# Attention two heads at a time: fp32 scores on the two halves of the partitions, a joint tile for the last 64 queries, and probabilities times v in two query groups

## The chip, the cores and the metric

One core of a Trainium2 chip runs the whole program in one launch. The metric is device time in microseconds (us). Times come from three plain runs; one more execution was taken with the hardware profiler, and its span, chain and rows are what the sections below quote.

## The reference

Three stages follow each other. Shapes: attention with batch 2, 8 heads, 576 positions, head dimension 64; then 1152 tokens of width 512.

```python
scores = scale * np.matmul(q, k.transpose(0, 1, 3, 2))
cum = np.cumsum(np.log(np.clip(f, 0.0001, 1.0)), axis=-1)
decay = cum[:, :, :, None] - cum[:, :, None, :]
scores = np.where(causal, -1000000000.0, scores + decay)
attn = np.exp(scores - np.max(scores, axis=-1, keepdims=True))
attn = attn / (np.sum(attn, axis=-1, keepdims=True) + 1e-09)
x = np.matmul(attn, v)                      # -> (B*S, H*D) = (1152, 512)

logits = x @ w_gate                         # 8 experts, one per token, at most 288 tokens each
h = np.maximum(disp[e] @ w1[e], 0.0)        # 512 -> 1024
y = gate_w * (h @ w2[e])                    # 1024 -> 512, tokens over the capacity give 0

h = y @ w_in                                # 512 -> 2048
g = np.where(h >= 1, h, np.where(h <= -1, 0.0, (h + 1) ** 2 / 4))
return g @ w_out                            # 2048 -> 512
```

## The kernel before

The program is written engine by engine; each engine's instructions stand in the order of the code, and semaphores join them. The change concerns the attention stage, about the first 190 us, and a few lines of the routing that follows.

**Attention.** There are 16 heads, taken one after another. A head has five tiles of queries (`NT`), the first of 64 queries and the others of 128 (`Q0`, `QN`, lines 43 to 45); tile t has as many keys as positions up to its end, `W[t]`: 64, 192, 320, 448, 576. A *step* n is one tile of one head, 80 steps in all. Loads are made by pairs of heads: q and k of two heads lie side by side in the columns of `qk_nat`, so that one transpose gives q (or k) of both heads, head 0 on partitions 0 to 63 and head 1 on 64 to 127 of `qk_t`.

What happens to a step, by engine:

- TensorE, `score` (L444): q times k in fp32 over 64 partitions, half of the array (L455), then the causal mask as a bf16 product with the identity over the whole array (L458). Scores of successive steps rotate over three PSUM banks.
- VectorE, `maximum` (L810): adds the decay, writes the result to `sc` and its minimum per row (the scores are negated) to `nmax`.
- ScalarE, `exponent` (L665): exp with the row sum.
- TensorE, `probs_t` (L467): transposes the probabilities, one transpose per block of keys (L474), t+1 in step t.
- ScalarE `probs_hi` (L674) and VectorE `probs_lo` (L824): the transposed probabilities leave PSUM as two rounded halves, high and low, whose sum is the fp32 value.

Per head there are also: `times_v` (L477), 16 matmuls of probabilities times v over the two halves; its copy on VectorE (`copy_output`, L838); `output` (L495), which transposes back and gives the router's products at once (five fp32 products of 72 columns); `normalize` (L850) with the inverted sums; and the cut of v into high and low halves on ScalarE and VectorE (`cut_v_hi`, `cut_v_lo`, L683 and L831). Per pair there are ten transposes for q and k (`transposed`, L433, L439). `times_v`, `output` and the transposes of q and k share banks 6 and 7, in turn, by `banks67_free` (L428).

TensorE's order is a loop over n, which holds no plan but this:

```python
518            for n in range(STEPS + 5):
520                if n < 3:
521                    spin(4, 5)
522                if n + 2 < STEPS:
523                    score(n + 2)
524                if 1 <= n <= STEPS:
525                    probs_t(n - 1)
526                if t == 1 and h // 2 + 1 < PAIRS:
527                    transposed(h // 2 + 1, h % 2)
528                if t == 3 and h >= 1:
529                    times_v(h - 1)
530                if t == 4 and h >= 1:
531                    output(h - 1)
```

`spin` (L461) issues filler matmuls (128 x 512, bf16, operands of ones) whose results are not used. They stand in the start, four in each of the first 15 calls of `probs_t` (L471), at the end of the attention and in the routing. The loops of VectorE (L857) and ScalarE (L693) are written in the same manner.

**Weights.** The expert weights come in chunks of 1 MB through three stage buffers (`load_chunk`, L218) and are cut into high and low halves of a slot (`cut_hi` L254, `cut_lo` L263), two instructions per chunk on each engine. `EARLY` (L272) puts eight such halves, four chunks, into the attention's steps.

**Routing.** After the last head VectorE works out the experts and each token's place, with one product of TensorE in between (L537 to L543), behind 24 fillers (L534). GpSimd scatters the rows to memory (L389), SyncE reads them back in sorted order (L339), and TensorE, which has 104 fillers in the meantime (L555), transposes them for expert 0. Then the experts follow and the dense stage, three fp32r products for each fp32 one.

## Time and profile before

| | us |
|---|---|
| median of three runs | 643.51 (642.74 to 643.65) |
| the profiled execution, its time | 643.43 |
| the profiled execution, its span | 641.0 |
| TensorE busy | 624.9 (97%) |
| TensorE weight loads busy | 528.1 (82%) |
| VectorE busy | 344.1 (54%) |
| ScalarE busy | 297.7 (46%) |
| GpSimd busy | 43.2 (7%) |
| TensorE's mean granted clock | 0.995 of full speed |

The time is taken around the execution and the span from the first to the last instruction, so 2.4 us lie around the span. Busy time of TensorE is that of its matmul records; a record lasts longer than it holds the array, since matmuls overlap, so the chain of waits, which counts from start to start, is the better measure of what each piece takes. An engine is called idle when it does not execute, whatever it waits for.

### The profile page before, as it was taken

How to read it: one execution, taken by the hardware profiler on the slowest of the kernel's cores; microseconds unless marked ns; L12 is line 12 of the kernel's file. 1: busy time of each engine (PE TensorE's matmuls, PEld its weight loads, DVE VectorE, ACT ScalarE, POOL GpSimd, SP SyncE). 2: the span in 40 equal slices, each digit the busy share in tenths (PEclk: the TensorE clock that was granted, in tenths of full speed). 3: DMA queues.
4: the chain of work that ended last, by engine and by line, in shares of the span. 5: the costliest groups of instructions: out<-in, count | busy, mean ns of one | idle time of the engine just before them, and what ended most of it. 6: DMA issues, size and time to landing. Idle time of an engine off the chain costs nothing.

```text
span 641.0 us, 9891 instructions
## 1 busy us (share of the span) xinstructions
PE 624.9 (97%) x3868; PEld 528.1 (82%) x3868; DVE 344.1 (54%) x689; ACT 297.7 (46%) x594; POOL 43.2 (7%) x59
## 2 busy tenths in 40 slices
PE   8999999999999999999999999999999999999993
PEld 3567677676664599999999999998999999999992
DVE  3456777766663134745756558478633433334332
ACT  3545666766521133644734646476533333333330
POOL 8000000000004205000000000000000010001001
PEclk9999999999999999999999999999999999999998
DMA  6830353127002603455256254554200010001001
GB/s 144 281 90 4 93 148 91 45 64 252 1 2 92 207 1 131 137 193 198 97 173 222 102 197 153 177 198 131 66 1 0 2 51 0 1 1 49 1 0 49
DMA packets 51565, 61.59 MB, mean 96 GB/s; under 512 B 30752, under 2 KB 30752, under 8 KB 51520
## 3 DMA queue, kind: packets, MB, share of 16 engines
q1 hardware_dynamic: 49552, 56.20, 27.6%
q0 software_dynamic: 1968, 4.77, 2.1%
q8 instruction: 30, 0.49, 0.3%
q14 instruction: 15, 0.12, 0.1%
HBM read 56.19 MB, written 4.77 MB: 95 GB/s over the span
## 4 chain that ended last, share of the span: by engine, by line
PE 95%; DVE 2%; issue 1%; ACT 1%; POOL 0%; DVEq 0%; ACTq 0%
PE ps L563 11%; PE ps L564 11%; PE ps L565 11%; PE ps L464 9%; PE ps L455 8%; PE ps L637 5%; PE ps L638 5%; PE ps L639 5%; PE ps L620 5%; PE ps L622 5%; PE ps L621 5%; PE ps L489 5%; PE ps L474 4%; PE ps L504 3%; PE ps L458 2%; PE ps L439 1%
## 5 line engine op out<-in xcount | busy, mean ns | idle before, releaser
L268 DVE TENSOR_TENSOR slot<-stage,slot 128x1024 fp32r<-128x1024 f32 x80 | 95.4, 1220 | 21.1 <-ACT slot L261 21.1
L261 ACT ACTIVATE slot<-stage 128x1024 fp32r<-128x1024 f32 x80 | 81.4, 1051 | 4.6 <-DMA stage<-in_moe_w_in_dram 2.6
L778 ACT ACTIVATE act_t<-ps,half 128x384 f32<-128x384 f32 x48 | 27.9, 582 | 115.1 <-PE ps L622 115.1
L1027 DVE SCALAR_TENSOR_TENSOR act_t<-act_t 128x384 f32<-128x384 f32 x48 | 26.8, 559 | 98.9 <-ACT act_t L778 98.9
L563 PE MATMUL ps<-xe,slot 128*128 128x288 f32 x256 | 75.8, 296 | 0.3 <-DVE xe L979 0.3
L564 PE MATMUL ps<-xe,slot 128*128 128x288 f32 x256 | 75.6, 295 | 0.0
L564 PE MATMUL ps<-hid,slot 128*128 128x288 f32 x256 | 75.6, 295 | 0.0
L565 PE MATMUL ps<-xe,slot 128*128 128x288 f32 x256 | 75.3, 294 | 0.0
L565 PE MATMUL ps<-hid,slot 128*128 128x288 f32 x256 | 75.3, 294 | 0.0
L563 PE MATMUL ps<-hid,slot 128*128 128x288 f32 x256 | 75.2, 294 | 0.0
L753 ACT ACTIVATE hid<-ps 128x288 fp32r<-128x288 f32 x64 | 26.4, 412 | 99.7 <-PE ps L565 99.0
L464 PE MATMUL ps<-ones_b 128*128 128x512 bf16 x260 | 62.5, 387 | 3.1 <-DVE ones_b L797 3.1
L620 PE MATMUL ps<-y_t,slot 128*128 128x384 f32 x192 | 64.8, 338 | 0.0
L622 PE MATMUL ps<-y_t,slot 128*128 128x384 f32 x192 | 64.6, 336 | 0.0
L621 PE MATMUL ps<-y_t,slot 128*128 128x384 f32 x192 | 64.4, 335 | 0.0
L455 PE MATMUL ps<-qk_t 64*64 64x64 f32 (+2 forms) x192 | 63.5, 424 | 0.7 <-DVE nmax L820 0.7
L671 ACT ACTIVATE sc<-sc,nmax 64x64 f32<-64x64 f32 (+4 forms) x80 | 44.7, 558 | 36.4 <-DVE nmax L820 36.1
L971 DVE SCALAR_TENSOR_TENSOR hid<-ps,hid 128x288 fp32r<-128x288 f32 x64 | 29.0, 454 | 60.5 <-ACT hid L753 60.5
L637 PE MATMUL ps<-slot,g_t 128*128 128x512 f32 x144 | 56.7, 394 | 1.9 <-DVE g_t L1035 1.9
L820 DVE CUSTOM_DVE_ANT_0 sc<-ps,cb 64x64 f32<-64x64 f32 (+4 forms) x80 | 38.7, 484 | 35.0 <-PE ps L474 27.0
L638 PE MATMUL ps<-slot,g_t 128*128 128x512 f32 x144 | 56.6, 393 | 0.0
L639 PE MATMUL ps<-slot,g_t 128*128 128x512 f32 x144 | 56.0, 389 | 0.0
(129 smaller groups left out, 1136.7 us busy)
## 6 DMA issues: line engine op xcount, KB each, us to landing
stage<-in_moe_w_dram SPq DMA_DIRECT2D x32, 1024.0 KB, 5.2
cb<-c_scratch SPq DMA_DIRECT2D x16, 288.0 KB, 3.8
x_sorted<-x_scratch SPq DMA_DIRECT2D x9, 258.0 KB, 4.5
qk_nat<-in_q_dram SPq DMA_DIRECT2D x16, 128.0 KB, 2.9
qk_nat<-in_k_dram SPq DMA_DIRECT2D x16, 128.0 KB, 2.9
v_nat<-in_v_dram SPq DMA_DIRECT2D x16, 128.0 KB, 3.4
stage<-in_moe_w_in_dram SPq DMA_DIRECT2D x2, 1024.0 KB, 5.8
stage<-in_moe_w_out_dram SPq DMA_DIRECT2D x2, 1024.0 KB, 5.3
```

What stands on the lines that cost most here:

```text
L268: nc.vector.tensor_tensor(s[:, 1, at], stages[stage_of(g)[0]][:, at], s[:, 0, at].bitcast(F32), ALU.subtract).then_inc(w_lo, 1)
L455: mm(ps[0:QN[t], base + a:base + b], lhs, qk_t[rows, p % 2, 1, a:b], start=True, stop=bool(cut) and a == 0)
L464: mm(bank(b).rearrange("p (r c) -> p r c", r=4), ones_b[:], ones_b[:].unsqueeze(1).to_broadcast([P, 4, P]), start=True, stop=True)
L563: mm(bank(b, CAP), hi, x[:, 0], start=first, stop=False)
L564: mm(bank(b, CAP), lo, x[:, 0], start=False, stop=False)
L565: return mm(bank(b, CAP), hi, x[:, 1], start=False, stop=last)
L620: mm(bank(j % 2, TC), hi, y_t[:, 0, kk, TC * c:TC * c + TC], start=(kk == 0), stop=False)
L621: mm(bank(j % 2, TC), hi, y_t[:, 1, kk, TC * c:TC * c + TC], start=False, stop=False)
L622: last = mm(bank(j % 2, TC), lo, y_t[:, 0, kk, TC * c:TC * c + TC], start=False, stop=(kk == KD - 1))
L637: mm(b, gh, hi, start=(j == 0), stop=False)
L638: mm(b, gh, lo, start=False, stop=False)
L639: last = mm(b, gl, hi, start=False, stop=(j == NJ - 1))
```

## The change

Two heads are taken together.

- Queries are now cut into four tiles of 128 and a last one of 64 (`Q0`, `QN`); a step n is one tile of *both* heads, 40 steps, and a pair has nine *units* (`UNITS`): two for each of the tiles 0 to 3, one for the last.
- Tiles 0 to 3: the scores of head 0 use partitions 0 to 63, those of head 1 partitions 64 to 127, issued one behind the other into banks 0 and 1, then two masks. Widths are 128, 256, 384 and 512.
- The last tile is joint: the 64 queries of head 0 and the 64 of head 1 form 128 rows. q for it is laid out with zeros (`q_nat`, `QT` columns of `q_t`), so that one product over all 128 partitions gives head 0's scores in rows 0 to 63 and head 1's in rows 64 to 127. The decay has a third, joint piece (`cb[:, :, 2]`), and the row sum of head 1's half is moved by a product of one column into `rinv` (`output`, `invert_sums`).
- Scores have no rotation of banks any more: score n waits for the maxima of step n-1. Transposed probabilities rotate over banks 2, 3 and 4.
- Probabilities times v are done in two groups of queries, the first 256 (four matmuls per head) and the other 320 (ten per head), with a copy of each: VectorE's `copy_first`, ScalarE's `copy_second`.
- The cut of v goes to GpSimd, both heads in one copy and one subtraction.
- The fillers in `probs_t` are gone, and there are 12 instead of 24 and 98 instead of 104 in the routing.
- One weight slot less fits beside the attention: six early half cuts instead of eight; chunk 3 is cut after the routing, and chunk 6 is loaded behind the sorted rows.

The core of the diff:

```diff
-Q0 = [0, 64, 192, 320, 448]
-QN = [64, 128, 128, 128, 128]
+Q0 = [0, 128, 256, 384, 512]
+QN = [128, 128, 128, 128, 64]
+UNITS = 2 * NT - 1
+QT = 4 * P + 2 * D
+G1, G2 = 2 * P, S - 2 * P
...
-        EARLY = {6 + 7 * i: (i // 2, i % 2) for i in range(8)}
+        EARLY = {n: (i // 2, i % 2) for i, n in enumerate([9, 14, 19, 24, 29, 34])}
...
                 for hh in range(2):
                     sp.dma_start(cb[:, p % 2, hh, :], c_dram[2 * p + hh:2 * p + hh + 1, :].partition_broadcast(P)
                                  ).then_inc(c_in[p % 2], 16)
+                for hh in range(2):
+                    sp.dma_start(cb[64 * hh:64 * hh + 64, p % 2, 2, :],
+                                 c_dram[2 * p + hh:2 * p + hh + 1, :].partition_broadcast(64)).then_inc(c_in[p % 2], 16)
...
+            for p in range(PAIRS):
+                pool.wait_ge(v_in[p % 2], 48 * (p // 2 + 1))
+                if p >= 2:
+                    pool.wait_ge(pv_ps, 4 * (p - 1))
+                nat = v_nat[:, p % 2].rearrange("p t h d -> p h t d")
+                g.tensor_copy(vs[:, p % 2, :, :, 0, :], nat).then_inc(v_hi, 1)
+                pool.wait_ge(v_hi, p + 1)
+                g.tensor_tensor(vs[:, p % 2, :, :, 1, :], nat, vs[:, p % 2, :, :, 0, :].bitcast(F32), ALU.subtract).then_inc(v_lo, 1)
...
+            def score(n):
+                p, t = divmod(n, NT)
+                if t == 0:
+                    pe.wait_ge(qk_sb, 2 * p + 2)
+                if n >= 1:
+                    pe.wait_ge(maxed, units_to(n - 1))
+                qs = slice(Q0[t], Q0[t] + P)
+                if t < LAST:
+                    for hd in range(2):
+                        r = slice(64 * hd, 64 * hd + 64)
+                        mm(bank(hd, W[t]), q_t[r, p % 2, qs], k_t[r, p % 2, 0:W[t]], start=True, stop=False)
+                    for hd in range(2):
+                        last = mm(bank(hd, P, Q0[t]), ident_b[:], mask_b[:], start=False, stop=True)
+                else:
+                    mm(bank(0), q_t[:, p % 2, qs], k_t[:, p % 2, 0:Q0[t]], start=True, stop=True)
+                    mm(bank(1, D), q_t[:, p % 2, qs], k_t[:, p % 2, Q0[t]:S], start=True, stop=False)
+                    last = mm(bank(1, D), ident_b[:], mask4_b[:], start=False, stop=True)
+                last.then_inc(scores, 1)
...
+            def times_v_first(p, hd, b):
+
+                pe.wait_ge(pt_lo, UNITS * p + 3 + hd)
+                pe.wait_ge(v_lo, p + 1)
+                for part in range(2):
+                    for j in range(2):
+                        last = mm(bank(b, G1 - P * j, P * j), vs[:, p % 2, hd, j].rearrange("p x d -> p (x d)"),
+                                  pt1[:, hd, part, j, P * j:G1], start=(part == 0 and j == 0), stop=(part == 1 and j == 1))
+                last.then_inc(pv_ps, 1)
...
             score(0)
             score(1)
+            for n in range(STEPS + 1):
+                p, t = divmod(n, NT)
                 if n < 3:
                     spin(4, 5)
+                if n >= 1:
+                    probs_t(n - 1)
+                more = p + 1 < PAIRS
+                if t == 0 and more:
+                    pe.wait_ge(qk_in[(p + 1) % 2], 112 * ((p + 1) // 2 + 1))
...
+                    transposed(p + 1, 0)
+                if t == 1:
+                    if p >= 1:
+                        times_v_second(p - 1, 0, 5)
+                    if more:
+                        pe.wait_ge(qk_sb, 2 * (p + 1) + 1)
+                        transposed(p + 1, 1)
+                if t == 2 and p >= 1:
...
+                    times_v_second(p - 1, 1, 6)
+                if t == 3:
+                    if p >= 1:
...
+                        output(p - 1, 0, 7)
+                        pe.wait_ge(o2_sb, 2 * p - 1)
+                    times_v_first(p, 0, 5)
+                if t == 4:
+                    if p >= 1:
+                        output(p - 1, 1, 6)
+                        pe.wait_ge(xl_sb, 2 * p - 1)
...
+                    times_v_first(p, 1, 7)
+                if n + 2 < STEPS:
+                    score(n + 2)
...
-            spin(104, 3)
+            spin(98, 3)
```

How the instructions stand, at three places. First TensorE in the middle of the loop, from a score of 320 keys on (L455 scores, L458 the mask, L474 transposes of probabilities, L439 those of q and k). Before:

```order
L455 MATMUL ps<-qk_t 128x320 [waits maxed]
L458 MATMUL ps<-mask_b,ident_b 128x128
L474 MATMUL ps<-ident,sc 64x128 [waits exped,pt_lo]
L474 MATMUL ps<-ident,sc 128x128 x4
L455 MATMUL ps<-qk_t 128x448 [waits maxed]
L458 MATMUL ps<-mask_b,ident_b 128x128
L474 MATMUL ps<-ident,sc 64x128 [waits exped,pt_lo]
L439 MATMUL ps<-ident,qk_nat 128x128 [waits xl_sb,qk_in0]
L439 MATMUL ps<-ident,qk_nat 128x128 x4
L455 MATMUL ps<-qk_t 128x448 [waits maxed]
L455 MATMUL ps<-qk_t 128x128
L458 MATMUL ps<-mask_b,ident_b 128x128
```

Now, from the k transposes of a tile-1 step on (L482 transposes of q and k, L495 the scores of a head, L497 the masks, L513 transposes of probabilities, L532 the second group of times v):

```order
L482 MATMUL ps<-ident,k_nat 128x128 [waits qk_sb]
L482 MATMUL ps<-ident,k_nat 128x128 x4
L495 MATMUL ps<-k_t,q_t 128x512 [waits maxed]
L495 MATMUL ps<-k_t,q_t 128x512
L497 MATMUL ps<-mask_b,ident_b 128x128 x2
L513 MATMUL ps<-ident,sc 128x128 [waits pt_lo,exped]
L513 MATMUL ps<-ident,sc 128x128
L513 MATMUL ps<-ident,sc 128x128 [waits pt_lo,exped]
L513 MATMUL ps<-ident,sc 128x128
L532 MATMUL ps<-pt,vs 128x320 [waits pt_lo,qk_sb]
L532 MATMUL ps<-pt,vs 128x320 x2
```

Scores of two heads now stand next to each other, each with its mask behind both, and a score comes last in its step instead of first.

Second, VectorE in the middle of the loop (the pair of ISA rows is one maximum with its row result, `pt` the low half of the probabilities). Before:

```order
L820 ISA sc,nmax<-ps,cb 128x448 [waits pt_ps,scores]
L820 ISA nmax 128x1
L827 TENSOR_TENSOR pt<-ps,pt 128x64 [waits pt_hi]
L820 ISA sc,nmax<-ps,cb 128x576 [waits pt_ps,scores]
L820 ISA nmax 128x1
L827 TENSOR_TENSOR pt<-ps,pt 128x2x128 [waits pt_hi]
L842 COPY ot<-ps 128x576 [waits ox_ps,pv_ps]
```

Now:

```order
L913 ISA sc,nmax<-ps,cb 128x512 [waits pt_ps,scores]
L913 ISA nmax 128x1
L913 ISA sc,nmax<-ps,cb 128x512 [waits pt_ps,scores]
L913 ISA nmax 128x1
L919 TENSOR_TENSOR pt<-ps,pt 128x2x128 [waits pt_hi] x2
L913 ISA sc,nmax<-ps,cb 128x576 [waits pt_ps,scores]
L913 ISA nmax 128x1
L919 TENSOR_TENSOR pt<-ps,pt 128x3x128 [waits pt_hi] x2
L929 TENSOR_SCALAR rinv<-rowsum 128x10 [waits exped]
L933 TENSOR_SCALAR rinv<-ps 64x1 [waits ox_ps,sum_ps,r_inv]
L935 RECIPROCAL rinv<-rinv 128x10 [waits r_inv]
L940 TENSOR_TENSOR xl<-ps,rinv 128x360 [waits r_inv,ox_ps]
```

Two maxima stand together, and the inversion of the sums, which waits for an output product of TensorE, stands in the same queue ahead of the next maxima.

Third, TensorE in the start, from score 0 on (L464 and L475 are fillers). Before:

```order
L455 MATMUL ps<-qk_t 128x448 [waits maxed]
L458 MATMUL ps<-mask_b,ident_b 128x128
L464 MATMUL ps<-ones_b 128x512 x4
L474 MATMUL ps<-ident,sc 64x128 [waits exped]
L439 MATMUL ps<-ident,qk_nat 128x128 [waits qk_sb,qk_in1]
L439 MATMUL ps<-ident,qk_nat 128x128 x4
```

Now:

```order
L495 MATMUL ps<-k_t,q_t 128x256 [waits maxed]
L495 MATMUL ps<-k_t,q_t 128x256
L497 MATMUL ps<-mask_b,ident_b 128x128 x2
L475 MATMUL ps<-ones_b 128x512 x4
L482 MATMUL ps<-ident,q_nat 128x128 [waits qk_sb,qk_in1]
L482 MATMUL ps<-ident,q_nat 128x128 x4
L495 MATMUL ps<-k_t,q_t 128x384 [waits maxed]
```

The transposes of pair 1's q, which wait for that pair's loads, came after the fourth score; now they stand in front of the third.

## Rows read from the trace of the kernel before

**Rows 1.** The page, busy time, share of the span and instructions
```profile
PE 624.9 (97%) x3868; PEld 528.1 (82%) x3868; DVE 344.1 (54%) x689; ACT 297.7 (46%) x594; POOL 43.2 (7%) x59
```
**Rows 2.** Busy time by engine in ten heads, then clock, DMA share, GB/s
```profile
64.14:163.93 99.79, 99.11 (x631) 70.84 (x631) 71.76 (x207) 66.25 (x177) 0.00 (x0) 1.00 0.39 111
```
**Rows 3.** Chain of waits, start, us on the chain, what, in 46 to 58 us
```profile
46.49 0.26 PE ps L455 x2
...
48.20 1.89 PE ps L489 x16
50.08 0.52 PE ps L455 x2
50.60 0.16 PE ps L458
50.76 0.86 PE ps L464 x4
51.62 0.44 PE ps L474 x4
52.06 1.31 PE ps L504 x10
53.37 0.73 PE ps L455 x2
...
55.68 0.95 PE ps L455 x2
...
56.89 0.55 PE ps L439 x5
57.44 1.17 PE ps L455 x4
```
**Rows 4.** Timeline of the weight loads of a 576-key score
```profile
97.34 0.29 PEld L455 LDWEIGHTS ps<-qk_t 64*128 64x128 f32 x2 [0.17 <-issue]
97.83 0.19 PEld L455 LDWEIGHTS ps<-qk_t 64*128 64x128 f32 x1 [0.19 <-issue]
```
**Rows 5.** Groups of instructions, 60 to 180 us: busy us, mean ns, idle before
```profile
L820 DVE CUSTOM_DVE_ANT_0 sc<-ps,cb 128x576 f32<-128x576 f32 x12 | 9.1, 755 | 6.5 <-PE ps L474 6.5
L820 DVE CUSTOM_DVE_ANT_0 sc<-ps,cb 128x320 f32<-128x320 f32 x12 | 5.9, 489 | 5.1 <-PE ps L474 5.1
L827 DVE TENSOR_TENSOR pt<-ps,pt 128x640 fp32r<-128x640 f32 x12 | 9.9, 824 | 1.1
L835 DVE TENSOR_TENSOR vs<-v_nat,vs 128x320 fp32r<-128x320 f32 x12 | 5.8, 480 | 0.0
L268 DVE TENSOR_TENSOR slot<-stage,slot 128x1024 fp32r<-128x1024 f32 x6 | 7.3, 1209 | 0.8 <-ACT slot L261 0.8
L679 ACT ACTIVATE pt<-ps 128x640 fp32r<-128x640 f32 x12 | 8.4, 703 | 11.9 <-PE ps L474 11.8
```
**Rows 6.** The start: timeline, DMA issues, DMA share by 1 us up to 40
```profile
7.69 0.81 SPq L312 DMA_DIRECT2D cb<-c_scratch  x2
11.02 1.16 SPq L297 DMA_DIRECT2D qk_nat<-in_k_dram  x2
11.60 0.33 PE L455 MATMUL ps<-qk_t 64*64 64x64 f32 x2
12.43 1.27 POOL L373 COPY rg<-ident 64x512 f32<-64x512 f32 x2
12.47 0.22 DVE L820 CUSTOM_DVE_ANT_0 sc<-ps,cb 64x64 f32<-64x64 f32 x1 [6.54 <-DMA cb<-c_scratch]
qk_nat<-in_q_dram SPq DMA_DIRECT2D x6, 128.0 KB, 4.0
DMA  0116785005999999479999999999945000000000
```
**Rows 7.** The end of the attention: the chain, VectorE's timeline in the routing
```profile
188.50 5.18 PE ps L464 x24
194.30 0.17 DVE L930 TENSOR_SCALAR small<-ps 128x8 f32<-128x8 f32 x1 [1.76 <-PE ps L542]
```

More of the change, by code:

```diff
@@ L95, in program @@
         pad = sb("pad", [P, 2 * CH - NG * 2 * TC - 3 * DM])
-        slots = [sb(f"slot{i}", [P, 2, CH], F32R) for i in range(4)]
+        slots = [sb(f"slot{i}", [P, 2, CH], F32R) for i in range(3)]
         early = ExitStack()
@@ L339, in _ @@
                 sp.dma_start(x_sorted[:, t, :], x_dram[t * P:t * P + P, :]).then_inc(xs_in[t], 16)
-            for g in range(7, LATE):
+            for g in range(6, LATE):
                 load_chunk(sp, g)
@@ L374, in _ @@
                                    ident[r:r + 64, r:r + 64].unsqueeze(1).to_broadcast([64, HEADS, D])))
-            step(g.iota(tok_i[:], pattern=[[S, BATCH], [P, NT]], base=-64, channel_multiplier=1))
-            for b in range(BATCH):
-                step(g.iota(tok_i[:, b * NT:b * NT + 1], pattern=[[1, 1]], base=b * S, channel_multiplier=1))
+            step(g.iota(tok_i[:], pattern=[[S, BATCH], [P, NT]], base=0, channel_multiplier=1))
             step(g.tensor_copy(tok_f[:], tok_i[:]))
@@ L484, in times_v @@
                 for part in range(2):
                     for j in range(NT):
-                        for a, b in ((0, 320), (320, S)):
-                            a = max(a, Q0[j])
-                            if a < b:
-                                last = mm(ps[:, base + a:base + b], vs[:, h % 2, j].rearrange("p x d -> p (x d)"),
-                                          pt[:, h % 2, part, j, a:b], start=(part == 0 and j == 0),
-                                          stop=(part == 1 and (j == NT - 1 if b == S else j == 2)))
@@ L492, in times_v @@
-                last.then_inc(pv_ps, 1)
-                banks67.append((ot_sb, h + 1))
-            def output(h):
-                if h == BH - 1:
-                    spin(4, 0)
-                banks67_free()
-                if h == 0:
+                        a = max(Q0[j] - G1, 0)
+                        last = mm(bank(b, G2 - a, a), vs[:, p % 2, hd, j].rearrange("p x d -> p (x d)"),
+                                  pt2[:, hd, part, j, a:G2], start=(part == 0 and j == 0), stop=(part == 1 and j == LAST))
@@ L501, in output @@
+                last.then_inc(pv_ps, 1)
+            def output(p, hd, b):
+                if p == 0 and hd == 0:
                     pe.wait_ge(wg_in, 16 * 2 * HEADS)
                     pe.wait_ge(consts, 1)
+                if hd == 0:
+                    pe.wait_ge(exped, UNITS * (p + 1))
+                    mm(bank(b, 1, 448, 64), ident[:, 64:128], rowsum[:, p % 2, 0, LAST:NT], start=True, stop=True).then_inc(sum_ps, 1)
+                pe.wait_ge(o1_sb, 2 * p + hd + 1)
+                pe.wait_ge(o2_sb, 2 * p + hd + 1)
@@ L535, in _ @@
+            times_v_second(end, 0, 5)
+            pe.wait_ge(xl_sb, 2 * end)
+            times_v_second(end, 1, 6)
+            spin(4, 0)
+            pe.wait_ge(o1_sb, 2 * end + 2)
+            output(end, 0, 7)
+            output(end, 1, 6)
+            spin(12, 3)
             pe.wait_ge(r_onehot, 1)
@@ L691, in _ @@
             qk_copy(0, 1)
-            exponent(0)
+            for u, hd in units(0):
+                exponent(0, u, hd)
             for n in range(STEPS + 1):
-                h, t = divmod(n, NT)
-                if n + 1 < STEPS:
-                    exponent(n + 1)
-                if n >= 1:
-                    probs_hi(n - 1)
-                if t == 1 and h // 2 + 1 < PAIRS:
-                    qk_copy(h // 2 + 1, h % 2)
-                if t == 4:
-                    cut_v_hi(h)
+                p, t = divmod(n, NT)
+                new = units(n) if 1 <= n < STEPS else []
+                old = units(n - 1) if n >= 1 else []
+                for i in range(2):
+                    if i < len(new):
+                        exponent(n, *new[i])
+                    if i < len(old):
+                        probs_hi(n - 1, *old[i])
+                if t <= 1 and p + 1 < PAIRS:
+                    qk_copy(p + 1, t)
+                if t in (1, 2) and p >= 1:
+                    copy_second(p - 1, t - 1)
@@ L703, in _ @@
                 if n in EARLY:
                     cut_hi(*EARLY[n])
+            for hd in range(2):
+                copy_second(PAIRS - 1, hd)
             act.wait_ge(r_steps, 2)
@@ L714, in _ @@
                              ACT.Copy, scale=small[:, 3, i:i + 1]).then_inc(xr_a, 1)
+            for part in range(2):
+                cut_hi(3, part)
             def sorted_copy(t):
@@ L856, in _ @@
[L856 to L872 removed]
+                    dve.wait_ge(pt_ps, units_to(n - 3))
@@ L875, in _ @@
+            invert_sums(PAIRS - 1)
+            for hd in range(2):
+                normalize(PAIRS - 1, hd)
             steps = [0]
@@ L958, in _ @@
                                 ALU.mult).then_inc(xr_v, 1)
+            for part in range(2):
+                cut_lo(3, part)
             def sorted_copy(t):
```

377 lines of the change are left out of this document (192 added, 185 removed).

## The prediction

> **What bounds the kernel now.** I read the page first: TensorE is busy 97% of the span, the vector engine 54% [rows 1]. That is an average over stages, so the windows come next. In ten heads of the attention loop (99.79 us) TensorE is busy 99.11 us, VectorE 71.76 and ScalarE 66.25, and the granted clock stays at 1.00, the 2.4 GHz level [rows 2]. So a head costs 9.98 us, a pair 19.96, and TensorE sets it; VectorE works 14.35 us per pair, ScalarE 13.25. The chain of waits then gives the head piece by piece [rows 3]: scores 0.26 (64 keys), 0.52 (192), 0.73 (320), 0.95 (448) and 1.17 (576), together 3.63; five masks at 0.16, 0.80; fifteen transposes of probabilities at 0.11, 1.65; five transposes of q or k, 0.55; 16 matmuls of probabilities times v, 1.88, or 0.117 each; ten records of the output product, 1.31. The sum is 9.82, so only 0.16 of a head, 0.3 of a pair, is waiting. In the same rows the early heads carry four filler matmuls (0.86) in every step, and nothing waits for anything else: they lie on the path.
>
> **A price list from these rows.** The score rows lie on a line: 0.20 us, and 1.70 ns per key. The 0.20 is what a score pays whatever its width; the mask behind it takes 0.16 where its 128 columns of bf16 should take a quarter of a filler's 0.215, 0.054, so some 0.1 of it belongs to the change between half and full array too. The timeline shows the rest of it: the weight load of a score waits 0.17 us after the previous matmul, and a third load of the 576-key score begins only at 97.83, when the second matmul record begins [rows 4]. Each fp32 product is two records, so two weight loads of 0.19 us and two passes.
>
> **The change, TensorE's part, per pair of heads.**
> Scores of tiles 0 to 3: widths 128, 256, 384 and 512 for both heads, four excursions to the half array instead of ten. An excursion costs 0.20 + 0.16 + 0.05 for the second mask, 0.41; four are 1.65. The passes are 2 x 1280 keys x 1.70 ns = 4.35 us if the heads run one after the other; no row of before has two heads side by side, so this is bounded. If only the second record of head A runs beside the first of head B, three of four passes remain: 3.26. If both heads run together, 2.18. I take 3.8, midway between 4.35 and 3.26: the records stand in the order A, A, B, B, and a load that begins only with the record ahead of it [rows 4] eats 0.19 us of each overlap, which is most of it on the narrow tiles (a pass of 128 keys is 0.11).
> Tile 4, joint over the full array: 512 x 1.70 = 0.87, two narrow records at 0.131 (the output product's pace), a mask of 0.05: 1.18, with no excursion. Scores in all 6.63.
> Transposes of probabilities: 25 x 0.11 = 2.75, against 30. Of q and k: ten, 1.10, as before. Probabilities times v: 28 matmuls instead of 32, with 6400 columns instead of 7424, at 0.117: 3.28, and 0.07 for four groups instead of two, 3.35. Output: 2.62 as before, and a one-column fp32 product for the row sums, 0.26: 2.88. Total 16.71. To this I add the waiting of before, 0.3: **17.0 us per pair against 19.96**.
>
> **What runs beside it.** VectorE loses the v cut (2 x 0.48 of its 14.35) and does about the same columns otherwise (3136 instead of 3200); 13.4 of 17.0. ScalarE loses its half of that cut as well, so at most 13.2 of 17.0 [rows 5]. GpSimd takes the v cut, once per pair: a copy and a subtraction of 640 columns. Its copy of 512 columns on half the partitions took 0.64 [rows 6], and a pair has 17 us of its time; a factor of five above that row would still be hidden.
> New waits: scores now have one pair of banks, so score n+2 waits for the maxima of n+1. In front of it in TensorE's queue stand transposes and products, which cover it. The thinnest cover is tile 0: ten transposes, 1.10, against two maxima of 256 keys, each under 0.49 [rows 5]. At tile 2 it is 0.44 + 1.2 = 1.64 against two of 512, under 1.51. Where a weight cut (1.2 us on VectorE) stands in front, the cover is short by some 0.3, in six pairs; that is in the 0.3. The second group of times v waits for the joint tile's low half: 0.55 for its transposes, 0.70 and 0.82 behind them [rows 5], about 2.1 in a step of 2.7.
>
> **The start.** Before, scores begin at 11.60 [rows 6]. Both decay rows land at 12.47; two more pieces at 0.4 us of issue each move this to 13.3 [rows 6]. Two maxima, score 1 and four fillers bring us to 15.9. Now all of pair 1's q and k is needed at once: its last issue ended at 12.18, plus 0.8 and one more piece 0.6, plus 4.0 to landing, 17.6 [rows 6]. From there the path is work: 18.2, 19.7 (score 2), 23.3, 25.7, 27.6, 30.1 after steps 1 to 4 (fillers only in 1 and 2), 30.7 after the joint transposes. Then pair 2's q is needed. Before, the DMA engines were full until about 31 us, behind 3 MB of weights [rows 6]; with 3 us of extra issues ahead, 34. So TensorE stands still here for some 3 us, and I call this the dearest new wait. The 60 fillers taken out of the first three heads (12.9 us on the path) are therefore only partly gained.
> Then seven pairs: 34.0 - 0.55 + 7 x 17.0 = 152.45. The last has neither the next pair's two scores (1.96) nor q and k (1.10): 149.4. The tail: joint transposes 0.55, eight fillers 1.73, second groups 2.4, four fillers 0.86, outputs 2.88, together 8.4: the last output ends at 157.8. Before it ended at 188.50 [rows 7]. **30.7 us less.**
>
> **Routing.** Before, 24 fillers stood in front of the routing product and VectorE waited 1.76 us for it [rows 7]; with 12 it gets the product when its own data is ready, 1.4 earlier. The 98 fillers behind it instead of 104 are worth between 0 and 1.3 (six at 0.216), by when the sorted rows land; I take 0.6. Chunk 3's cut (four instructions, those of VectorE 1.2 us each) moves into the ten microseconds in which ScalarE and VectorE wait for the scatter, and chunk 6's load behind the sorted rows is needed an expert later: nothing. The experts and the dense stage are untouched.
>
> **Sum.** 30.7 + 2.0 = 32.7. The profiled execution took 643.43 us (span 641.0), and the median of the runs is 643.51, so one base serves: 643.4 - 32.7 = 610.7. **I forecast 611 us.** What a measurement of this kernel can tell from no change is about 0.2%, 1.3 us.
>
> **Rivals.**
> No overlap of the two heads (chance 0.25): the passes take 4.35 instead of 3.8. 8 x 0.55 = 4.4 more, 615. For it: the doubled fp32 records in strict order, and that no row shows two half arrays at work. Against: the heads write different banks and read different partitions.
> Full overlap (0.10): 2.18 instead of 3.8, 13 less, 598. In the rows, one head's record holds the array for its whole pass. The Trainium skill, TensorE: Matmul & The Clock Gate, section on packing small matmuls, says products on different row groups start some 4 ns apart, so two take the time of one; by that the sum would be this 598. The same section says that matmuls begin and end in program order, which with A, A, B, B allows the 3.26 at best, a time near 606. No run of before shows either.
> More waits than the covers allow (0.12): VectorE runs at 13.4 of 17.0 in strict order, with copies and inversions that wait for TensorE ahead of the next maxima. One microsecond more per pair is 8 us, two are 16: 619 to 627.
> A serial loop, slower than before (0.03): if TensorE at every step had nothing to do before score n+2, it would wait for both heads' maxima. These are 2 x 1280 + 576 columns, by the 0.755 and 0.489 rows [rows 5] 1.04 ns each and 0.15 per instruction, 4.6 us per pair, with hand-overs 5.1. Eight pairs: 41 us, 652. It decides once the mean wait of a step exceeds 32.7 / 40 = 0.8 us. Against it stand the covers above.
> That the change does not do what it says is the first of these rivals: the halves would not run together.
>
> **How the numbers follow.** My forecast has 0.50, with its own range 606 to 614 (3.26 to 4.2 of passes). From 602 to 622 only most of the full overlap and the dearer half of the waits are left out, under 0.2. All cases but the serial loop are faster: 0.96; 0.01 for no change, 0.03 for slower.
>
> **What would show it.** Two heads' score records that overlap in the timeline, and a score step of 512 keys of about 1.9 us; a pair of 17.0 us with TensorE busy throughout; a standstill at about 31 us ended by a DMA; the last output at about 158; VectorE waiting for the routing product under half a microsecond. Wrong I would be if a pair lasts over 18 us, with waits of score products on maxima as the releaser, or if the half arrays gain nothing.

## The result, and the profile after

The changed kernel takes 605.77 us (median of four runs, 605.13 to 606.28) against 643.58 for the kernel before (642.74 to 643.74) on the same chip: a ratio of 0.9414, 95% interval 0.9398 to 0.9431, or 37.8 us less. The forecast was 611, so the time lies in the range, 5 us below the number given for it. The profiled execution took 606.28 us with a span of 604.4, 36.6 less than the 641.0 before; the sums below are made in spans.

The page of the kernel after, busy time by engine and the granted clock in 40 slices, answers to [rows 1]:

```profile
PE 576.3 (95%) x3694; PEld 505.5 (84%) x3694; DVE 323.4 (53%) x641; ACT 286.4 (47%) x570; POOL 61.5 (10%) x75
...
PEclk9969999999999999999999999999999999999997
```

The clock line has a 6 in the third slice, 30 to 45 us. More on that below.

Busy time by engine in the start, in pieces of 5 us, and in five pairs of heads (the counterpart of [rows 2]) (columns: PE, weight loads, DVE, ACT, POOL, granted clock, DMA share, GB/s):

```profile
30.00:35.00 5.00, 0.00 (x0) 0.00 (x0) 0.86 (x3) 1.02 (x3) 0.00 (x0) 0.59 0.93 208
35.00:40.00 5.00, 4.95 (x19) 3.54 (x20) 1.47 (x6) 2.12 (x7) 0.00 (x0) 0.50 1.11 247
40.00:45.00 5.00, 5.00 (x31) 3.88 (x31) 1.96 (x6) 3.03 (x9) 0.17 (x1) 0.88 0.34 72
...
61.61:140.64 79.03, 76.00 (x567) 59.53 (x566) 58.84 (x176) 57.84 (x160) 10.38 (x9) 1.00 0.47 123
```

A pair lasts 79.03 / 5 = 15.80 us, not 17.0, and TensorE now stands still for 3.03 us in five pairs. From 30 to 35 us it does not run at all.

TensorE's timeline in one pair (start, duration, line, what, and in brackets the idle time before with its releaser):

```profile
85.91 0.92 PE L495 MATMUL ps<-k_t,q_t 64*128 64x384 f32 x4 [0.49 <-DVE nmax L913]
86.75 0.28 PE L497 MATMUL ps<-mask_b,ident_b 128*128 128x128 bf16 x2
...
89.03 1.13 PE L495 MATMUL ps<-k_t,q_t 64*128 64x512 f32 x4
90.10 0.29 PE L497 MATMUL ps<-mask_b,ident_b 128*128 128x128 bf16 x2
...
95.34 0.68 PE L522 MATMUL ps<-pt,vs 128*128 128x256 f32 x4
95.95 0.49 PE L495 MATMUL ps<-k_t,q_t 64*128 64x128 f32 x4
96.37 0.28 PE L497 MATMUL ps<-mask_b,ident_b 128*128 128x128 bf16 x2
...
99.18 0.70 PE L495 MATMUL ps<-k_t,q_t 64*128 64x256 f32 x4
99.82 0.28 PE L497 MATMUL ps<-mask_b,ident_b 128*128 128x128 bf16 x2
```

From the start of a score to the start of its mask: 0.42, 0.64, 0.84 and 1.07 us for 128, 256, 384 and 512 keys. With 0.20 for the excursion [rows 3] the passes of 512 keys take 0.87 = 512 x 1.70 ns: what one head alone would take. The weight loads say the same. For 512 keys, in the kernel after:

```profile
89.03 0.30 PEld L495 LDWEIGHTS ps<-k_t,q_t 64*128 64x128 f32 x4 [0.17 <-issue]
90.09 0.11 PEld L497 LDWEIGHTS ps<-mask_b,ident_b 128*128 128x128 bf16 x2 [0.76 <-issue]
```

All four loads are over within 0.30 us, where one head's third load began only with the second record [rows 4].

The same step and two groups of probabilities times v in the chain of waits, the view from which [rows 3] and the forecast's prices come:

```profile
87.27 1.24 PE ps L532 x10
...
89.11 1.06 PE ps L495 x4
...
90.83 1.24 PE ps L532 x10
```

Between the last two starts lie 1.72 us: 1.06 for the scores, 0.44 for four transposes of probabilities, and 0.22 for the two masks.

The bracket at 85.91 is a wait of 0.5 us in each pair with a weight cut. VectorE's timeline where it comes from, one pair later:

```profile
98.97 0.52 DVE L940 TENSOR_TENSOR xl<-ps,rinv 128x360 f32<-128x360 f32 x1
99.41 0.41 DVE L925 COPY ot<-ps 128x256 f32<-128x256 f32 x1
99.74 1.22 DVE L276 TENSOR_TENSOR slot<-stage,slot 128x1024 fp32r<-128x1024 f32 x1
100.87 0.42 DVE L913 CUSTOM_DVE_ANT_0 sc<-ps,cb 128x256 f32<-128x256 f32 x1
101.22 0.08 DVE L913 DVE_READ_ACCUMULATOR2_ANT nmax<- 128x1 f32 x1
101.22 0.42 DVE L913 CUSTOM_DVE_ANT_0 sc<-ps,cb 128x256 f32<-128x256 f32 x1
```

The second mask of this step is through at about 100.1, but the cut stands in front of the two maxima of 256 keys in VectorE's queue, and they begin at 100.87. TensorE, in the step of tile 0, waits for them before it can write the next scores into the same banks.

The standstill of the start, in TensorE's timeline, and behind it the timeline of SyncE's queue:

```profile
35.05 1.33 PE L482 MATMUL ps<-ident,q_nat 128*128 128x128 f32 x5 [5.15 <-DMA k_nat<-in_k_dram]
```

```profile
19.90 1.62 SPq L231 DMA_DIRECT2D stage<-in_moe_w_dram  x3
21.57 0.51 SPq L311 DMA_DIRECT2D q_nat<-in_q_dram  x1
22.11 3.84 SPq L313 DMA_DIRECT2D q_nat<-in_q_dram  x1
...
30.29 2.39 SPq L318 DMA_DIRECT2D k_nat<-in_k_dram  x1
```

Three weight chunks are issued ahead of pair 2's q and k; the issues behind them take up to 3.84 us instead of 0.5. TensorE stands still for 5.15 us. Once the data is there, five transposes take 1.33 us instead of 0.71, at the clock of the windows above.

The end of the attention and the routing (counterparts of [rows 7]) begin with these rows:

```profile
154.16 2.76 PE L475 MATMUL ps<-ones_b 128*128 128x512 bf16 x12
157.88 0.21 PE L623 MATMUL ps<-onehot,tri_b 128*128 128x80 bf16 x1 [0.95 <-DVE onehot L1009]
```

The last output ends at 154.2 instead of 188.5, 34.3 less. The first expert's first matmul starts at 186.48, before at 223.03, so the routing is 2.2 shorter. The rest of the program lasts 417.9 us now and 418.0 before.

### The profile page after: what moved, and what is told of

Read it like the earlier page. It is cut to its first block, busy times and chain, and to the rows that moved or that the text cites. A ratio compares the mean times of both kernels' runs of the same rounds, so it can differ in the third digit from the quotient of the medians.

```text
span 604.4 us, 9541 instructions
## 1 busy us (share of the span) xinstructions
PE 576.3 (95%) x3694; PEld 505.5 (84%) x3694; DVE 323.4 (53%) x641; ACT 286.4 (47%) x570; POOL 61.5 (10%) x75
## 4 chain that ended last, share of the span: by engine, by line
PE 82%; DVE 5%; SPq 4%; issue 3%; DMA 2%; POOL 2%; ACT 2%; DVEq 0%; ACTq 0%
PE ps L649 11%; PE ps L650 11%; PE ps L651 11%; PE ps L723 5%; PE ps L724 5%; PE ps L725 5%; PE ps L706 5%; PE ps L708 5%; PE ps L707 5%; PE ps L532 4%; PE ps L495 3%; PE ps L513 2%; PE ps L547 2%; SPq L313 1%; POOL x_scratch L423 1%
## 5 line engine op out<-in xcount | busy, mean ns | idle before, releaser
L913 DVE CUSTOM_DVE_ANT_0 sc<-ps,cb 128x128 f32<-128x128 f32 (+4 forms) x72 | 34.8, 516 | 42.9 <-PE ps L497 27.6
L649 PEld LDWEIGHTS ps<-xe,slot 128*128 128x128 f32 x256 | 48.3, 189 | 0.8 <-DVE xe L1075 0.8
L651 PEld LDWEIGHTS ps<-hid,slot 128*128 128x128 f32 x256 | 48.4, 189 | 0.0
L651 PEld LDWEIGHTS ps<-xe,slot 128*128 128x128 f32 x256 | 48.4, 189 | 0.0
```

The costliest lines, as they stand in the source:

```text
L649: mm(bank(b, CAP), hi, x[:, 0], start=first, stop=False)
L651: return mm(bank(b, CAP), hi, x[:, 1], start=False, stop=last)
L913: V.tensor_tensor_reduce(out=to, in0=src, in1=c, scale=1.0, scalar=3.0e38, op0=ALU.add, op1=ALU.min, accum_out=nmax[:, n % 4, hd:hd + 1]). ...
```

## The experiments

All edits are made on the changed kernel. The theory at the outset: two heads on the two halves of the partitions run together for the whole of their passes, and what keeps the time from 598 is the start (a late transfer, then a low clock) and the maxima behind the weight cut.

### Both heads on the same half

Head 1's scores are replaced by head 0's, so that part of the computation is left out; every instruction keeps its size.

```diff
-                        r = slice(64 * hd, 64 * hd + 64)
+                        r = slice(0, 64)
```

> Edit: the scores of tiles 0 to 3 of both heads use partitions 0 to 63, so no two halves of the array can work side by side; head 1 then gets head 0's scores, which is left out of the computation. Theory 'full overlap': in the changed kernel the passes of a pair take 2.18 us instead of 4.35 one after the other; a 512-key score step of 1.07 us becomes 1.9 us, and a pair of 15.8 us becomes 17.4 to 18.0 (part of the 0.5 us wait at tile 0 may be absorbed): 617 to 623 us. Rival 'three of four passes': 1.1 us per pair, about 614 us. Rival 'no overlap, the short step comes from something else': 606 us.

Measured: 621.32 us (618.4 to 624.46) against 644.11 for the kernel before, ratio 0.9635 (0.9594 to 0.9676). TensorE's timeline and its weight loads:

```profile
99.35 1.98 PE L495 MATMUL ps<-k_t,q_t 64*128 64x512 f32 x4
101.27 0.28 PE L497 MATMUL ps<-mask_b,ident_b 128*128 128x128 bf16 x2
```

```profile
99.35 0.29 PEld L495 LDWEIGHTS ps<-k_t,q_t 64*128 64x128 f32 x2 [0.17 <-issue]
99.89 0.19 PEld L495 LDWEIGHTS ps<-k_t,q_t 64*128 64x128 f32 x1 [0.24 <-issue]
100.32 0.19 PEld L495 LDWEIGHTS ps<-k_t,q_t 64*128 64x128 f32 x1 [0.24 <-issue]
```

The step of 512 keys takes 1.92 instead of 1.07, its loads are spread out, and a pair (60.59 to 78.09) takes 17.50. The arithmetic closes: 15.80, and 2.18 for the passes of a second head, less the 0.49 of waiting, which is gone because the longer scores cover it, is 17.49. So the half arrays are worth 2.18 us of passes per pair, 1.70 with the wait taken off, which is 13.6 us in eight pairs. The medians are 15.5 us apart, but the times of this kernel spread over 6 us, and in the profiled execution the granted clock is also 0.50 from 40 to 45 us, where the changed kernel has 0.88; part of the 15.5 is the clock. This is also what the forecast's rival without overlap would have looked like; its own number was 615.

### The order of the two heads' records

The 512 keys of tile 3 are split in two products of 256 per head. The first kernel issues both of head 0, then both of head 1; the second alternates.

```diff
-                    for hd in range(2):
+                    parts = [(0, 256), (256, 512)] if t == 3 else [(0, W[t])]
+                    for hd, (a, b) in [(hd, ab) for hd in range(2) for ab in parts]:
                         r = slice(64 * hd, 64 * hd + 64)
-                        mm(bank(hd, W[t]), q_t[r, p % 2, qs], k_t[r, p % 2, 0:W[t]], start=True, stop=False)
+                        mm(bank(hd, b - a, a), q_t[r, p % 2, qs], k_t[r, p % 2, a:b], start=True, stop=b < W[t])
```

(The alternating one has the two loops in the other order.)

> Edit: in tile 3 each head's 512 keys are two products of 256, in the order A, A, B, B. Theory 'products on different halves start without regard to those ahead of them on the other half': the score step of tile 3 stays near 1.1 us, as two heads side by side. Rival 'products start in program order, and the overlap of 1.07 us came only from the two records of one product': A's second product must start before B's first, so three of four quarter passes are left, 0.20 + 3 x 0.43 = 1.48 us. Without any overlap 1.9 us. The kernel's time changes by 0 to 3 us.

> Edit: as in the kernel with A, A, B, B, but in the order A, B, A, B. Both theories expect 1.1 us for the score step of tile 3: program order allows full overlap here. If it takes longer than 1.2 us, the split itself costs something and the A, A, B, B step has to be read against this one.

Measured, one execution each: 607.71 and 605.81 us, both beside 643.62 for the kernel before. TensorE's timelines, first head by head, then alternating:

```profile
105.07 1.14 PE L496 MATMUL ps<-k_t,q_t 64*128 64x256 f32 x8
106.14 0.28 PE L498 MATMUL ps<-mask_b,ident_b 128*128 128x128 bf16 x2
```

```profile
103.91 1.14 PE L496 MATMUL ps<-k_t,q_t 64*128 64x256 f32 x8
104.98 0.28 PE L498 MATMUL ps<-mask_b,ident_b 128*128 128x128 bf16 x2
```

1.07 us in both, as without the split. Four records of head 0 in front of head 1's do not keep head 1 waiting. The 1.9 us between the two times are not from this step: the head-by-head run's last output ends 1.2 us later, from a start that was later, and it waits 1.39 instead of 0.41 us for the sorted rows.

### Pair 2's loads first

```diff
+            load_pair(2)
             load_chunk(sp, 0)
             load_chunk(sp, 1)
             load_chunk(sp, 2)
             for p in range(2, PAIRS):
-                load_pair(p)
+                if p > 2:
+                    load_pair(p)
```

> Edit: pair 2's q and k are loaded ahead of the first three weight chunks instead of behind them. Theory 'the standstill at 30 us is pair 2's load behind 3 MB of weights': the 5.2 us of standing still goes, and with it the 8 us at the 1.2 GHz level that follow, worth some 4 us: 596 to 598 us. Rival 'the weights then come late and their cuts stall ScalarE and VectorE': the first cut is in step 9, so at 50 us; at most a part of the gain is lost: 600 us. Rival 'the DMA engines are full in any order': under 2 us of gain.

Measured: 598.98 us (598.83 to 599.63), ratio 0.9301 (0.9285 to 0.9318). The transposes of pair 2's q start at 29.20, and the windows show the clock at 1.00 from 20 to 45 us (same columns as above):

```profile
30.00:35.00 5.00, 4.98 (x35) 3.35 (x36) 2.80 (x8) 4.10 (x15) 0.00 (x0) 1.00 0.99 377
35.00:40.00 5.00, 5.00 (x37) 4.19 (x36) 3.51 (x11) 4.44 (x13) 0.00 (x0) 1.00 1.14 223
```

The last output ends at 145.7, 8.5 earlier. Of this 5.85 are the transposes that start earlier (35.05 to 29.20); the 2.6 that are left fit the clock, next, which had been expected to be worth 4. The median is 6.8 lower and not 8.5: here the routing lasted 1.1 us longer, as the sorted rows came later. The weight chunks are issued 4.3 us later, and no wait for them shows in the attention.

### Warm through the standstill

24 fillers in front of the wait for pair 2's q.

```diff
+                    if p == 1:
+                        spin(24, 6)
                     pe.wait_ge(qk_in[(p + 1) % 2], 112 * ((p + 1) // 2 + 1))
```

> Edit: 24 filler matmuls (5.2 us) in front of the wait for pair 2's q, so TensorE works through the standstill. Theory 'the standstill also costs the clock': the granted clock between 30 and 43 us stays at full speed, and the work behind it, 8 us at the half level, takes 4 less: about 602 us. Rival 'the clock is not what limits there': 606 us.

Measured: 605.27 us (603.23 to 605.82), ratio 0.939 (0.9371 to 0.9408). The clock stays at 1.00 from 30 to 45; one of the windows (same columns as above):

```profile
35.00:40.00 5.00, 5.00 (x36) 3.57 (x36) 1.45 (x6) 2.21 (x8) 0.00 (x0) 1.00 0.91 227
```

The q transposes start at 36.03, 0.98 later than without fillers, and the last output ends 1.83 earlier, so the low clock costs 2.8 us, not the 4 that were expected. The expected 602 did not come about, and the time alone would not tell this kernel from the changed one: the transposes start later, and in the profiled execution the sorted rows also came later (the routing lasted 1.4 longer).

### The weight cut elsewhere

First two steps later, which puts it in front of the two maxima of 512 keys; then, below, one step earlier.

```diff
-        EARLY = {n: (i // 2, i % 2) for i, n in enumerate([9, 14, 19, 24, 29, 34])}
+        EARLY = {n: (i // 2, i % 2) for i, n in enumerate([11, 16, 21, 26, 31, 36])}
```

> Edit: the six early weight cuts move two steps on, from the step of tile 4 to that of tile 1. Theory 'the 0.5 us wait of every pair for the maxima of tile 1 comes from the 1.2 us cut ahead of them in VectorE's queue': the wait at tile 0 goes in six pairs, 15.8 becomes 15.3: about 603 us. Rival 'VectorE is late there with or without the cut, by the normalization and the copy': no change, 606 us. Rival 'the cut stalls the new place instead': 606 us or more.

Measured: 614.13 us (612.75 to 615.64), ratio 0.954 (0.9519 to 0.9561), slower than the changed kernel. The wait in the step of tile 0 is gone, a longer one stands ahead of the joint tile's score, and a pair lasts 17.15. TensorE's timeline, then VectorE's:

```profile
111.72 1.12 PE L499 MATMUL ps<-k_t,q_t 128*128 128x512 f32 x2 [1.53 <-DVE nmax L913]
```

```profile
109.22 1.22 DVE L276 TENSOR_TENSOR slot<-stage,slot 128x1024 fp32r<-128x1024 f32 x1 [2.53 <-ACT slot L269]
110.37 0.68 DVE L913 CUSTOM_DVE_ANT_0 sc<-ps,cb 128x512 f32<-128x512 f32 x1
```

VectorE's half of the cut needs ScalarE's half, which stands in ScalarE's queue behind a copy of k that itself waits for TensorE, and two maxima of 512 keys stand behind the cut. The theory that the cut would cost nothing in another step fell; the cut's own wait has to be counted.

Then the other way:

```diff
-        EARLY = {n: (i // 2, i % 2) for i, n in enumerate([9, 14, 19, 24, 29, 34])}
+        EARLY = {n: (i // 2, i % 2) for i, n in enumerate([8, 13, 18, 23, 28, 33])}
```

> Edit: the six early weight cuts move one step forward, from the step of tile 4 to that of tile 3. Theory 'VectorE has to be free when tile 1's scores are done, and after tile 3's step the next score is covered by eight transposes, the output and a group of times v': the 0.5 us wait at tile 0 goes and no other takes its place, 0.5 us in six pairs: about 603 us. Rival 'VectorE's queue carries the delay on to the same place': no change, 606 us. Rival 'like the move to tile 1, it makes a larger wait': 609 us or more.

Measured: 605.16 us (604.11 to 606.73), ratio 0.9397 (0.9385 to 0.941), the same as the changed kernel within what can be told. The wait of 0.5 is gone, but a pair lasts 15.67 (85.61 to 101.28): 0.12 of 0.5 is kept. VectorE is now later in the step before, and TensorE waits for its copy of the first group instead:

```profile
84.94 0.74 PE L482 MATMUL ps<-ident,q_nat 128*128 128x128 f32 x5 [0.26 <-DVE ot L925]
```

The last output ends at 153.5, 0.7 earlier, though pair 2's q came 0.45 later than in the changed kernel.

### Fillers back

The four fillers in front of each of the first 15 transpositions of probabilities, as before the change.

```diff
+                    spin(4 if u < 15 else 0, PT_BANKS[u][0])
```

> Edit: four filler matmuls in front of the transposes of each of the first 15 units, as before the change. Theory 'fillers lie on the path wherever TensorE does not wait': 60 fillers are 12.9 us; nine of the 15 groups (7.7 us) stand in pair 0, ahead of the standstill, and fill waiting time of which there is 5.2 us; the clock stays up, which gives back 3; the other six groups (5.2 us) cost in full in pair 1: 606 + 12.9 - 5.2 - 3 = about 611 us. Rival 'they are free, as TensorE waits anyway': 603 to 606 us. Rival 'all on the path': 618 us.

Measured: 610.79 us (609.58 to 612.78), ratio 0.9499 (0.9477 to 0.9521). The last output ends at 157.65, 3.5 later; the median is 5.0 over that of the changed kernel. The 60 fillers take 12.9 us of TensorE, but pair 2's q transposes start at 36.20 against 35.05: most of the fillers lie where TensorE would stand still, and the clock stays at 1.00. So taking them out gained 3.5 to 5 us, not 12.9.

### More work for GpSimd

GpSimd copies v four times instead of once.

```diff
-                g.tensor_copy(vs[:, p % 2, :, :, 0, :], nat).then_inc(v_hi, 1)
-                pool.wait_ge(v_hi, p + 1)
+                for i in range(4):
+                    g.tensor_copy(vs[:, p % 2, :, :, 0, :], nat).then_inc(v_hi, 1)
+                    pool.wait_ge(v_hi, 4 * p + i + 1)
```

> Edit: GpSimd copies v four times instead of once for each pair; the result is the same. In the changed kernel GpSimd works 2.26 us per pair of 15.8, so it should come to 5 to 6 us per pair. Cover theory (GpSimd's cut is off the path and disturbs nobody): 605.8, pair period 15.8, VectorE's durations as they were. Rival (GpSimd and VectorE get in each other's way when both read and write SBUF, so that VectorE's rows get longer and the wait at tile 0 grows): 0.3 to 1 us per pair, 608 to 614, with longer means in VectorE's rows. Second rival (the first group of times v waits for the low half of v): only in pair 0 or 1, at most 3 us.

Measured: 612.49 us (611.08 to 613.44), ratio 0.9512 (0.9497 to 0.9526), 6.7 us over the changed kernel. A pair lasts 16.69 (88.79 to 105.48), 0.89 more. Of the timeline of all engines, one row of GpSimd and one of VectorE:

```profile
98.24 1.55 POOL L417 TENSOR_TENSOR vs<-v_nat,vs 128x640 fp32r<-128x640 f32 x1
98.56 1.26 DVE L930 TENSOR_SCALAR rinv<-rowsum 128x10 f32<-128x10 f32 x1
```

The groups of VectorE from 60 to 140 us, of this kernel and of the changed one:

```profile
L930 DVE TENSOR_SCALAR rinv<-rowsum 128x10 f32<-128x10 f32 x5 | 6.3, 1259 | 0.0
...
L914 DVE CUSTOM_DVE_ANT_0 sc<-ps,cb 128x576 f32<-128x576 f32 x5 | 3.8, 757 | 4.2 <-PE ps L502 4.2
```

```profile
L913 DVE CUSTOM_DVE_ANT_0 sc<-ps,cb 128x576 f32<-128x576 f32 x5 | 3.8, 757 | 4.2 <-PE ps L501 4.2
...
L929 DVE TENSOR_SCALAR rinv<-rowsum 128x10 f32<-128x10 f32 x5 | 0.8, 162 | 0.0
```

The cover theory fell. The rival had the time and the place right, but not the form: its longer means are one row alone. One tiny instruction, ten columns read and written in SBUF, went from 0.162 to 1.259 us. It ends at 99.82, as GpSimd's subtraction does (99.79): it is held for as long as that one runs. The maximum of 576 keys, which reads PSUM and runs beside GpSimd's copies here (at 96.12) and beside its subtraction in the changed kernel (at 93.24), keeps its 757 ns. The 1.1 us then run down VectorE's queue: TensorE waits 0.99 instead of 0.49 us for the maxima of 256 keys, and 0.23 for a copy ahead of the transposes of q. GpSimd works 4.64 us per pair. The Trainium skill, SBUF — State Buffer, section SBUF: two separate sides, says that VectorE and GpSimd share a pair of ports by an exclusive lock, for a whole instruction; this trace agrees. In the changed kernel GpSimd is through by 94.54 and this instruction comes at 95.68, so the cut is hidden with about 1.1 us to spare, not by a factor of five. That GpSimd's copies would hold the instruction as its subtraction does is not shown.

### Together

Pair 2's loads first and the cut one step earlier:

> Edit: pair 2's loads ahead of the first weight chunks, and the weight cuts one step earlier, at tile 3. If the two gains are independent: 599.0 of the first and 0.7 of the second (the last output came 0.67 us earlier there), 598.3. If the second is taken back, since VectorE is the later one with the start shortened: 599.0. The last output should end at about 145.0.

Measured: 599.14 us (598.62 to 600.47), ratio 0.9316 (0.9303 to 0.9329). The last output ends at 145.34, 0.37 before that of the first edit alone, from a start of pair 2 that was 0.40 later; in the time the second edit is not to be seen.

Then besides, pair 0's joint decay pieces behind pair 1's q and k, with a semaphore of their own, and without the eight and four fillers at the end of the attention:

```diff
+                if p == 0:
+                    load_pair(1)
                 for hh in range(2):
                     sp.dma_start(cb[64 * hh:64 * hh + 64, p % 2, 2, :],
...
-                if p == 0:
-                    load_pair(1)
...
-            spin(8, 0)
...
-            spin(4, 0)
```

> Edit: as the combined one; besides, pair 0's joint pieces of the decay are issued behind pair 1's q and k (they are needed only at the last tile), and the eight and four fillers at the end of the attention are left out. The two joint pieces take 1.11 us of issue ahead of pair 1's loads. Theory (the first 17 us are set by SyncE's issues): pair 1's q transposes begin 1.1 us earlier, and the first maxima too; of the fillers at the end 0.3 us are on the path; together 1.4 us less, 596.9. Rival (the next wait takes the start's part back: low halves or maxima at 27 to 29 us, which begin only when VectorE is through): 0.3 us less, 598.0.

Measured: 597.36 us (596.77 to 600.28), ratio 0.9291 (0.9271 to 0.9312). The start is 1.26 earlier (pair 1's q at 15.63 against 16.89). Pair 2's q is still 1.26 earlier (28.34 against 29.60), so no next wait takes this back, and the rival is refuted. But the end is slower. TensorE's timeline:

```profile
137.61 4.06 PE L536 MATMUL ps<-pt,vs 128*128 128x320 f32 x20 [1.74 <-DVE pt L923]
...
141.90 4.76 PE L551 MATMUL ps<-rg,ot 128*128 128x72 f32 x20
```

Without fillers TensorE stands still for 1.74 us, and the granted clock is 0.88 from 135 to 140 us and 0.50 from 140 to 145. The profiled execution took 598.88 us; its mean clock, 0.985, is one of the two lowest of the five runs (the others 0.983, 0.991, 0.992 and 0.992), so three of them may have lost less. The last run puts the 12 fillers back and keeps all else:

> Edit: as the combined start, but the eight and four fillers at the end of the attention stay in. In the profile without them the clock fell to 0.50 there and twenty products of probabilities with v took 4.06 us instead of 2.81. If the fillers are what holds the clock, all rows of the end are at their old lengths, the last output ends at 144.1 (145.34 less the 1.26 of the start) and the time is 595.5 to 597. If the clock falls there in any case: 597 to 599, as without them.

```profile
138.11 2.81 PE L536 MATMUL ps<-pt,vs 128*128 128x320 f32 x20
...
141.93 2.69 PE L551 MATMUL ps<-rg,ot 128*128 128x72 f32 x20
```

Measured: **596.58 us** (595.89 to 597.56), ratio 0.9274 (0.9262 to 0.9287), the fastest version here, 1.5% under the changed kernel. The clock stays at 1.00, the last output ends at 144.56. Twelve fillers that no result needs bring the last output 2.0 us forward (146.59 to 144.56) in the profiled runs, although the start was 0.48 later in this one. The medians differ by 0.8 only, the intervals of the two ratios overlap, and the spread without fillers is wider. Against the two edits together, 599.14, the time is 2.6 lower and the last output 0.78 earlier; the rest is again the sorted rows, for which TensorE waited 1.40 us there and not at all here.

## Why the prediction was right or wrong

**Right.** What bounds the kernel: TensorE paces the loop before and after. The excursions: 0.41 each was taken, and the 512-key step fits it, 1.06 + 0.22 in the chain of waits against 0.87 + 0.41. The joint tile, 1.18 against 0.94 + 0.17 and a short mask, 1.14. The output product, 2.88 against 2.83. The standstill at about 31 us, ended by a DMA, was foreseen with its cause: pair 2's q was forecast at 34 and came at 35.05, after 5.15 us of standstill where some 3 were forecast. The routing, 2.0 against 2.2, with VectorE waiting 0.39 us for its product. That the experts stay as they were.

**Wrong: the passes of the two heads.** "I take 3.8, midway between 4.35 and 3.26" was the step that failed; 2.18 was measured, and the rival "full overlap", which got 0.10, is what happens. The reason given was that the records stand in the order A, A, B, B and that a load begins only with the record ahead of it [rows 4]. That row shows one head on one half. Its third load waits because it goes to the half that is busy; a load for the other half does not wait, as the same-half run shows from one side and the four loads in 0.30 us from the other. With the records of head 0 all in front, the step still takes 1.07 us. The sign named for the forecast, a 512-key step of about 1.9 us, did not show either: with its masks the step takes 1.28, and 1.92 without masks is what two heads on one half take. For a pair the term is too dear by 1.62 us. The Trainium skill, TensorE: Matmul & The Clock Gate, Part 3: Packing small matmuls — row/col tiling, says that products on different row groups start some 4 ns apart and take little more than the time of one; the trace agrees, with 0.87 us of passes for 512 keys of two heads. The 3.26 that I derived from the same part's rule of program order did not come about. The rest of the pair's sum is off by little: probabilities times v take 2 x 0.60 and 2 x 1.24, 3.69, where the price of 0.117 per matmul gave 3.35; q and k 1.20 where it gave 1.10; the waits 0.5 where 0.3 stood. 17.0 - 1.62 + 0.34 + 0.1 + 0.2 - 0.09 for the joint tile and the output is 15.93, against 15.80 measured.

**Wrong in size: the thin cover at tile 0.** It was seen as "short by some 0.3" in six pairs and measured as 0.5. Moving the cut one step brought back 0.12 of it: the next wait for VectorE stands right behind.

**Missing: the clock after the standstill.** The prediction let the work go on at full pace after the DMA had landed. The granted clock is 0.50 from 35 to 40 us, and this cost 2.8 us by the run with fillers. The times of the transposes of q give 2.25 over five pairs of 15.80 (81.25 us from 35.05 to 116.30); the first of these pairs is the one without the wait of 0.5, which makes up the difference. The overlap was full, but the forecast of 598 for that case was missed by 8: the low clock and the later transfer are 3.3 of it, probabilities times v and the waits, 0.54 a pair, another 4.

**The ledger up to the last output.** Forecast 157.8. Pair 2's q later, +1.05; the clock, +2.25; six pairs at 15.80 instead of 17.0, -7.2; the last pair, 13.15 instead of 13.4, -0.25; the tail 8.9 instead of 8.4, +0.5. The sum is 154.15, measured 154.2. So 7.45 us in the pairs that the forecast did not have were half used up by 3.8 in the start and the tail that it did not have either; that 606 came so near to 611 was partly luck.

**The cover for GpSimd** was said to hold up to five times a row of 0.64. It holds for the 2.26 us that it takes, but at 4.64 us it costs 0.89 a pair. The prediction looked at what waits for v and not at what GpSimd holds up.

**Fillers.** "Only partly gained" was right: 3.5 to 5 us of 12.9.

What stays open is why the sorted rows come later in some executions: TensorE waits for them for 1.23 to 1.53 us in seven of the thirteen profiled executions of changed kernels, and for 0.41 us or less in the other six. It is not the chip: of the two kernels with split products, which ran on the same one, one waits 1.39 and the other 0.41. No run here varied it, and it can shift a difference of two medians by about 1 us.

## What to carry to other kernels

An independent second product on the other 64 partitions, issued right behind the first, cost no passes of its own here, in either order of records; price it at full overlap and then look for the waits, which become visible because the cover is thinner. Where a change shortens the compute, go through the transfer queue again: here the order of SyncE's issues was worth 6.8 us, nearly a fifth of what the change brought. Before taking out fillers, see whether TensorE stands still in their place: at the end of the attention 1.74 us of standstill cost more in clock, in the profiled execution, than the fillers took.

## What was not expected of the hardware

- Two fp32 products on the two row halves run together in full, also when each has two or four records and all of one head's come first: 1.07 us for 512 keys against 1.92 on one half.
- An instruction of VectorE with ten columns, SBUF to SBUF, takes 1.259 us instead of 0.162 beside a subtraction of GpSimd, while VectorE's maximum of 576 keys, which reads PSUM, keeps 757 ns beside GpSimd's copies and beside its subtraction.
- In one profiled execution a standstill of 1.74 us at the end of the attention was followed by a granted clock of 0.50 (TensorE's lower level, 1.2 GHz) from 140 to 145 us, and twenty products took 4.06 us instead of 2.81.
- Issues of loads behind three weight chunks of 1 MB take up to 3.84 us each on SyncE, where the same ones ahead of the chunks take 0.5 to 0.7.
